# A three-stage fused kernel: a new order of VectorE's and ScalarE's steps in its last stage

**Trace summary.** One profiled execution on the slowest core, in us unless ns is written; L12 is line 12 of the kernel. 1 busy time (PEld: TensorE's weight loads), 2 busy tenths in 40 slices (PEclk: granted clock), 3 DMA queues, 4 the chain that ended last, 5 costly groups with the idle time before them and its releaser, 6 DMA issues. The chain is left out here.

```text
span 853.6 us, 15487 instructions
## 1 busy us (share of the span) xinstructions
PE 802.4 (94%) x5654; PEld 700.6 (82%) x5654; DVE 588.0 (69%) x1254; ACT 419.3 (49%) x753; POOL 40.1 (5%) x48
## 2 busy tenths in 40 slices
PE   8999969899999999999998998999899998998998
PEld 6679759598898979798996886978779687796976
DVE  3766555557667575758888788587876878669683
ACT  3664242433525262532636647365564555546563
POOL 4342020010000000000000000000000000000000
PEclk9999989989999999999999999999999999999999
DMA  9862615835435362222452120121210212102101
GB/s 311 276 230 57 238 76 169 298 86 223 148 98 182 78 240 70 83 57 98 164 228 98 50 95 31 35 97 50 98 50 12 97 49 97 49 13 97 49 1 61
DMA packets 35001, 96.86 MB, mean 113 GB/s; under 512 B 2738, under 2 KB 9106, under 8 KB 30228
## 3 DMA queue, kind: packets, MB, share of 16 engines
q1 hardware_dynamic: 33476, 90.09, 31.0%
q10 hardware_dynamic: 1488, 6.30, 2.0%
HBM read 66.11 MB, written 30.28 MB: 113 GB/s over the span
## 5 line engine op out<-in xcount | busy, mean ns | idle before, releaser
L627 PE MATMUL ps<-w_in_split,v_hg_split 128*128 128x512 f32 x832 | 209.6, 398 | 24.7 <-DVE v_hg_split L1295 17.4
L627 PEld LDWEIGHTS ps<-w_in_split,v_hg_split 128*128 128x128 f32 x832 | 151.4, 188 | 77.0 <-DVE v_hg_split L1295 38.9
L451 PE MATMUL ps<-w_sp_split,v_hg_split 128*128 128x288 f32 x896 | 120.4, 295 | 1.7 <-DVE w_sp_split L1121 1.3
L451 PEld LDWEIGHTS ps<-w_sp_split,v_hg_split 128*128 128x128 f32 x896 | 119.2, 188 | 2.1 <-issue 1.5
L451 PE MATMUL ps<-x_operand_split,w_in_split 128*128 128x288 f32 x768 | 105.5, 298 | 2.6 <-ACT work L709 2.6
L451 PEld LDWEIGHTS ps<-x_operand_split,w_in_split 128*128 128x128 f32 x768 | 103.1, 189 | 5.2 <-ACT work L709 3.3
L482 PE MATMUL ps<-w_in_split,x_operand_split 128*128 128x512 f32 x384 | 93.5, 396 | 0.0
L915 ACT ACTIVATE work<-work 128x576 f32<-128x576 f32 x64 | 44.0, 687 | 94.0 <-DVE work L1284 94.0
L482 PEld LDWEIGHTS ps<-w_in_split,x_operand_split 128*128 128x128 f32 x384 | 70.4, 188 | 20.9 <-issue 6.1
L1244 DVE TENSOR_TENSOR h_and_sums<-work,ps 128x288 f32<-128x288 f32 x64 | 27.5, 453 | 71.7 <-PE ps L619 39.4
L1244 DVE TENSOR_TENSOR h_and_sums<-h_and_sums,ps 128x288 f32<-128x288 f32 x160 | 67.1, 448 | 7.7 <-PE ps L619 7.4
(11 more groups left out here) (125 smaller groups left out, 1101.7 us busy)
## 6 DMA issues: line engine op xcount, KB each, us to landing
kv_raw<-kv_main_dram SPq DMA_DIRECT2D x8, 2048.0 KB, 10.2
q_raw<-q_T_dram SPq DMA_DIRECT2D x8, 1152.0 KB, 7.1
operand_scratch<-t_then_s SPq DMA_DIRECT2D x8, 1152.0 KB, 5.3
operand_raw<-operand_scratch SPq DMA_DIRECT2D x8, 1152.0 KB, 5.4
sq_then_r<-r_scratch SPq DMA_DIRECT2D x14, 576.0 KB, 6.0
operand_scratch<-work SPq DMA_DIRECT2D x24, 288.0 KB, 2.6
operand_more_raw<-operand_scratch SPq DMA_DIRECT2D x8, 864.0 KB, 7.1
w_out_split_scratch<-v_hg_split ACTq DMA_DIRECT2D x2, 2048.0 KB, 10.5
```

What stands on the lines that cost most here:

```text
L451: last = pe.matmul(pair[bank][:, c, :], st, mo[:, c * HALF:(c + 1) * HALF], start=(n == 0), stop=(n == len(steps) - 1))
L627: last = pe.matmul(PS[:, ROW_BANK[i], :], x, wout2[:, w, F_ORDER[e], :], start=(e == 0 and n == 0), stop=(e == FT - 1 and n == len(PASSES) ...
```

**Old kernel.**

| | before |
|---|---|
| time, median of 3 runs | 854.7 us |
| the profiled execution: time / span | 855.42 / 853.6 us |
| TensorE (PE) busy in the span | 802.4 us (94%) |
| weight loads (PEld) busy | 700.6 us (82%) |
| VectorE (DVE) busy | 588.0 us (69%) |
| ScalarE (ACT) busy | 419.3 us (49%) |
| GpSimd (POOL) busy | 40.1 us (5%) |
| mean granted TensorE clock | 0.992 |

**Task.**

```python
kv = np.einsum('bhsd,bhse->bhde', k, v)
out = np.einsum('bhsd,bhde->bhse', q, kv)
x = out / np.sqrt(np.mean(out * out, -1, keepdims=True) + 1e-06) * g_norm   # heads side by side: (8, 576, 512)

h = np.maximum(x @ w_in, 0.0)
u, v = h[..., :512], h[..., 512:]
v_n = (v - mean(v)) / np.sqrt(var(v) + 1e-06)
v_s = np.einsum('ts,bsd->btd', w_spatial, v_n) + b_spatial[None, :, None]
x = (u * v_s) @ w_out

h = np.maximum(x @ w_in2, 0.0)                       # inner width 1024
conv = w[0] * shift(h, +1) + w[1] * h + w[2] * shift(h, -1)   # along the sequence, zero at the ends
return (h * 1.0 / (1.0 + np.exp(-conv))) @ w_out2
```

**Modification.** In the second phase, the order of VectorE's and ScalarE's steps is laid out anew; `sum_u2_c11` becomes two steps, and its wait on the engine's own earlier sums goes back one more sum. ScalarE's copies of a group's first product stand ahead of a sigmoid where they stood behind one or more. The blocks T1 and T3 change places in the operands' layout, so that the first four products find their operands in the first of the two loads. In the first phase's batches 1 and 2, w_out2's split moves: the high parts (ScalarE) from the v stage to a place between two steps of the u stage, the low parts from GpSimd to VectorE, ahead of the first gate. VectorE's bodies 1 and 2 come out of the loop for it.

```diff
--- before.py
+++ after.py
@@ -59,7 +59,7 @@
 
 BLK = 2 * HALF
 A11, A12, A22, S1, S2, S3, S4 = range(7)
-B11, B21, T2, T3, T1, T4, B22 = range(7)
+B11, B21, T2, T1, T3, T4, B22 = range(7)
 PRODUCTS = [(A11, B11), (S2, T2), (A12, B21), (S1, T1), (S4, B22), (S3, T3), (A22, T4)]
 NPROD = len(PRODUCTS)
 GROUPS = FT // 2
@@ -160,7 +160,7 @@
             return two_m[:, :, l * HALF:(l + 1) * HALF]
 
         TB = sb("t_then_s", [P, MT * S])
-        t_raw = {k: TB[:, i * BLK:(i + 1) * BLK] for i, k in enumerate((T2, T3, T1, T4))}
+        t_raw = {k: TB[:, i * BLK:(i + 1) * BLK] for i, k in enumerate((T2, T1, T3, T4))}
         s_raw = [TB[:, i * 2 * F1:(i + 1) * 2 * F1].rearrange("p (j n) -> p j n", j=2) for i in (0, 1)]
         rest_sb = TB[:, 0:M]
         o = 1024 + 2 * S
@@ -385,14 +385,6 @@
                 else:
                     pool.tensor_tensor(wspB[0:REST, :], sp_raw[0:REST, j, :], wspA[0:REST, :].bitcast(F32),
                                        ALU.subtract).then_inc(s_sp_lo, 1)
-            for f in range(FT):
-                pool.wait_ge(s_wo2_hi, f + 1)
-                if f:
-                    pool.wait_ge(s_wo2, f)
-                pool.tensor_tensor(wo2_lo[:, f % MT, :], wo2_raw[:, f % MT, :], wo2_hi[:, f % MT, :].bitcast(F32),
-                                   ALU.subtract).then_inc(s_wo2, 1)
-
-
         @block.tensor
         def _(pe):
             def kv_product(a):
@@ -750,11 +742,8 @@
                     if ahead and i in (0, 2):
                         o_copy(b + 1, i + 1)
                         square(b + 1, i + 1)
-                    if isinstance(b, int) and b in (1, 2):
-                        if i == 0:
-                            wo2_load(b - 1)
-                        else:
-                            wo2_split(b - 1, i - 1)
+                    if i == 0 and isinstance(b, int) and b in (1, 2):
+                        wo2_load(b - 1)
                 u_relu(b, 0)
                 if first:
                     sp_hi(3)
@@ -763,6 +752,9 @@
                 if ahead:
                     u_relu(b, 1)
                     v_hi(b, NT - 1)
+                    if isinstance(b, int) and b in (1, 2):
+                        for f in range(MT):
+                            wo2_split(b - 1, f)
                     u_relu(b, 2)
                     u_relu(b, 3)
                     if isinstance(b, int) and b in (1, 2):
@@ -935,51 +927,50 @@
                 first_copy(b, 0)
                 h_relu(b, 0)
                 tap1(b, 0)
-
                 h_relu(b, 1)
                 first_copy(b, 1)
                 tap1(b, 1)
                 sigmoid(b, 0)
+                h_hi(b, odd, 0)
                 h_relu(b, 2)
-                sigmoid(b, 1)
-
                 tap1(b, 2)
                 first_copy(b, 2)
-                h_hi(b, odd, 0)
+                sigmoid(b, 1)
                 h_relu(b, 3)
                 tap1(b, 3)
+                h_hi(b, odd, 1)
+                h_relu(b, 4)
                 sigmoid(b, 2)
-                h_relu(b, 4)
-
                 first_copy(b, 3)
-                h_hi(b, odd, 1)
+                tap1(b, 4)
                 h_relu(b, 5)
-                tap1(b, 4)
+                h_hi(b, odd, 2)
+                h_relu(b, 6)
                 sigmoid(b, 3)
-                h_relu(b, 6)
-
-                h_hi(b, odd, 2)
                 tap1(b, 5)
                 h_relu(b, 7)
+                h_hi(b, odd, 3)
                 sigmoid(b, 4)
-                h_hi(b, odd, 3)
                 tap1(b, 6)
+                h_hi(b, odd, 4)
                 sigmoid(b, 5)
-                h_hi(b, odd, 4)
                 tap1(b, 7)
-                sigmoid(b, 6)
-                h_hi(b, odd, 5)
-                sigmoid(b, 7)
                 if ahead:
                     operand_hi(b + 1, 0)
                     operand_hi(b + 1, 1)
-                h_hi(b, odd, 6)
+                h_hi(b, odd, 5)
+                sigmoid(b, 6)
                 if ahead:
                     operand_hi(b + 1, 2)
+                    operand_hi(b + 1, 3)
+                h_hi(b, odd, 6)
+                sigmoid(b, 7)
+                if ahead:
+                    operand_hi(b + 1, 4)
                 h_hi(b, odd, 7)
                 if ahead:
-                    for k in range(3, NPROD):
-                        operand_hi(b + 1, k)
+                    operand_hi(b + 1, 5)
+                    operand_hi(b + 1, 6)
                 for i in range(FULL):
                     act.wait_ge(s_out, b * FULL + i + 1)
                     act.wait_ge(s_od[i], DMA * b)
@@ -1031,7 +1022,7 @@
                 dve.wait_ge(s_std, a + 1)
                 if isinstance(a, int) and a == 1:
                     dve.wait_ge(s_rP, MT)
-                if not isinstance(a, int):
+                if not isinstance(a, int) or a > 1:
                     dve.wait_ge(s_rst, (a - 1) * 4 * DMA)
                 dve.reciprocal(r0[:, :], std[:, :]).then_inc(s_nr, 1)
                 dve.wait_ge(s_nr, a * 4 + 1)
@@ -1062,6 +1053,10 @@
                     dve.wait_ge(s_xr0, a + 1)
                     dve.tensor_tensor(x_rest[:, :, REST:P], o_T[:, :, FULL * P:S], x_rest[:, :, 0:REST].bitcast(F32),
                                       ALU.subtract).then_inc(s_xr, 1)
+
+            def wo2_low(h, f):
+                dve.wait_ge(s_wo2_hi, h * MT + f + 1)
+                dve.tensor_tensor(wo2_lo[:, f, :], wo2_raw[:, f, :], wo2_hi[:, f, :].bitcast(F32), ALU.subtract).then_inc(s_wo2, 1)
 
             def v_stats(b, i):
                 n = P if i < FULL else REST
@@ -1115,11 +1110,14 @@
                     if i:
                         v_lo(b, i - 1)
                     v_normalise(b, i)
-                v_lo(b, NT - 1)
                 if isinstance(b, int) and b == 0:
                     dve.wait_ge(s_b_hi, 1)
                     dve.tensor_tensor(wspB[96:97, :], b_raw[96:97, :], wspB[96:97, :].bitcast(F32),
                                       ALU.subtract).then_inc(s_b, 1)
+                v_lo(b, NT - 1)
+                if isinstance(b, int) and b in (1, 2):
+                    for f in range(MT):
+                        wo2_low(b - 1, f)
                 if not ahead:
                     combine_weights()
                 gate(b, 0)
@@ -1231,7 +1229,9 @@
             x_lo(0, 3)
 
             body(0, True)
-            with dve.Fori(1, B - 1) as b:
+            body(1, True)
+            body(2, True)
+            with dve.Fori(3, B - 1) as b:
                 body(b, True)
             body(B - 1, False)
 
@@ -1246,11 +1246,14 @@
             def own_sum(b, g, n):
                 dve.wait_ge(s_sum, b * PER_BATCH + g * NPROD + n)
 
-            def sum_u2_c11(b, g):
+            def sum_u2(b, g):
                 dve.wait_ge(s_x1, b * GROUPS + g + 1)
                 if g or not (isinstance(b, int) and b == 0):
-                    own_sum(b, g, 6 - NPROD)
+                    own_sum(b, g, 5 - NPROD)
                 add(b, g, u2, x1[g % 2], 1, 1)
+
+            def sum_c11(b, g):
+                dve.wait_ge(s_x1, b * GROUPS + g + 1)
                 add(b, g, h_block(g, 0), x1[g % 2], 2, 2)
 
             def sum_u4(b, g):
@@ -1296,7 +1299,8 @@
 
             def body2(b, odd, ahead):
                 first = isinstance(b, int) and b == 0
-                sum_u2_c11(b, 0)
+                sum_u2(b, 0)
+                sum_c11(b, 0)
                 if first:
                     t_a(B - 1)
                 sum_u4(b, 0)
@@ -1308,57 +1312,69 @@
                     t_c(B - 1)
                 sum_c22(b, 0)
                 sum_c21(b, 0)
-
-                sum_u2_c11(b, 1)
                 tap0(b, 0)
+                tap2(b, 0)
+                sum_u2(b, 1)
+                sum_c11(b, 1)
+                tap0(b, 1)
                 sum_u4(b, 1)
-                tap2(b, 0)
+                mul(b, 0)
                 sum_c12(b, 1)
                 sum_u3(b, 1)
-                tap0(b, 1)
+                tap2(b, 1)
                 sum_c22(b, 1)
                 sum_c21(b, 1)
-                tap2(b, 1)
-
-                sum_u2_c11(b, 2)
-                mul(b, 0)
+                h_lo(b, odd, 0)
+                sum_u2(b, 2)
+                tap0(b, 2)
+                sum_c11(b, 2)
                 sum_u4(b, 2)
-                tap0(b, 2)
+                mul(b, 1)
                 sum_c12(b, 2)
                 sum_u3(b, 2)
-                h_lo(b, odd, 0)
+                tap2(b, 2)
                 sum_c22(b, 2)
                 sum_c21(b, 2)
-                tap2(b, 2)
-
-                sum_u2_c11(b, 3)
-                mul(b, 1)
+                h_lo(b, odd, 1)
+                sum_u2(b, 3)
+                tap0(b, 3)
+                sum_c11(b, 3)
                 sum_u4(b, 3)
-                tap0(b, 3)
+                mul(b, 2)
                 sum_c12(b, 3)
+                tap2(b, 3)
                 sum_u3(b, 3)
-                h_lo(b, odd, 1)
```

(36 more changed lines are left out.)

**Predicted.** The prediction took VectorE's order to hold up TensorE in the second phase, with TensorE setting the pace afterwards. Sum: 854.7 - 46 (second phase) + 6 (waits) - 2 (split) = 813 us, 8 times in 10 between 804 and 830.

**After the run.**

| | before | after |
|---|---|---|
| time, median of 4 runs | 854.89 us (854.34 to 855.13) | 795.28 us (794.56 to 795.93) |
| the profiled execution: time / span | 855.42 / 853.6 us | 794.56 / 792.5 us |
| TensorE busy in the span | 802.4 us (94%) | 781.0 us (99%) |
| VectorE busy in the span | 588.0 us (69%) | 584.9 us (74%) |
| mean granted TensorE clock | 0.992 | 1.000 |

A forecast was written before the change was run, and what follows sets the result against it.

The forecast's parts named there:

- the second phase was held up by VectorE's order, not by its amount of work: Second phase: reordering VectorE's unchanged work, partly idle in product stages, should end it some 6 us earlier in each batch.
- The 49.5 us that the prediction gives as TensorE's wait: Second phase, w_out2 stage: TensorE waits for VectorE's low parts, 49.5 us in all over the phase.
- TensorE then sets the pace, with 92.8 us for two batches: Second phase: TensorE becomes the limit, two batches needing 92.8 us against 104.4; 11.6 us for each of four pairs, 46 us.
- The floor: Second phase, TensorE's least time for two batches: 2 x 22.3 + 2 x 21.4 + 5.35 = 92.8 us.
- The allowance of 0.8 us of waits in each batch: Second phase: waits left because VectorE and ScalarE have little slack in the last steps, 6 us in all.
- a copy behind a sigmoid was part of the lost time: Second phase: the last group's sums waited 1.62 us for ScalarE's first-product copy, behind a sigmoid and a relu.
- the one wait of 1.62 us that was named: Second phase: wait of the last group's sums for ScalarE's copy of that group's first product, 1.62 us.
- the new order sends the copies ahead: Second phase: copies go ahead, a multiplication and a low part precede the last sums; VectorE ends some 6 us earlier.
- the split's move gives back 2 us: First phase: taking w_out2's split out of the v stage may give back 2 us.
- TensorE's idle time of 6.7 us in a stretch of 56 us: First phase, a batch that splits w_out2: TensorE idled 6.7 of 56 us, the basis for giving back 2 us.
- it might come out slower because VectorE's early taps wait for ScalarE and hold the banks: Second phase: first taps wait for ScalarE's relus, holding PSUM banks; 1.6 us more each batch, 867 us; slower chance 0.03.

**Why the prediction was wrong in size, and in the second phase right in mechanism.**

The time fell by 59.6 us, from 854.89 to 795.28, where 42 us were forecast. Two causes make it up. The new order of VectorE's and ScalarE's steps in the second phase gave 41.4 us: TensorE no longer waits there, and two batches take 93.84 us in place of 104.40. The move of w_out2's split in the first phase gave 18.3 us (that move alone took the kernel from 854.97 to 836.7 us), where 2 were forecast.

- **That the second phase was held up by VectorE's order, not by its amount of work: right.** Before, VectorE was busy for 14.3 us of a 22.3 us product stage and then for 24.97 of the 26.99 us in which TensorE multiplies by w_out2. After, with the same work, it is busy for 19.3 us of either stage, and TensorE never waits for it in a steady batch. So 5 us of its work moved in each batch, where 6 were forecast. The 49.5 us that the prediction gives as TensorE's wait add the idle time of matmuls (15.2) and of their loads (34.3), which overlap; the sum does not use them.
- **That TensorE then sets the pace, with 92.8 us for two batches: right, 1 us short.** Two batches take 93.84 us, of 104.40 before, and TensorE is busy in all of it. The floor was 1 us low mostly because 24 matmuls by w_out2 take 5.45 us (21.80 for 96), not the 5.35 of their loads. The allowance of 0.8 us of waits in each batch was not needed: the steady batches have none. Forecast for the phase was 46 - 6 = 40 us, measured 41.4; that the two are so near is in part luck, since the floor counted 4 us of gain too much over the phase and the allowance 6 us too little.
- **That a copy behind a sigmoid was part of the lost time: right, and bigger than the one wait of 1.62 us that was named. That the new order sends the copies ahead: right for one copy only.** In the kernel before, VectorE's last step in the second and in the third group of sums was tap2; the sigmoid on ScalarE waited for it, the copy stood behind the sigmoid and one more step, and the next sum, VectorE's very next step, needed the copy. VectorE's waits for the copies came to 32.3 us over the phase. With these two copies alone put ahead in the kernel before, it took 829.41 us, 25.6 us less. But the change puts only the third group's copy ahead of its sigmoid; the fourth group's, the one with the wait of 1.62 us, stays behind it. What ends that wait is VectorE's new order, which puts other work (a group's last sums, a low part) between tap2 and the next group's first sum. With the second and third group's copies behind their sigmoids in the kernel after, so that no copy was ahead of a sigmoid that it stood behind before, two batches still took 93.84 us, and the kernel 798.18 us: 38.5 of the 41.4 us without the copies. The two remedies overlap; their gains can't be added up. How the 41.4 us divide among the other parts of the new order stays open.
- **That the split's move gives back 2 us: this is the step that failed.** It gave 18.3 us, nine times as much. The prediction took TensorE's idle time of 6.7 us in a stretch of 56 us around one of the two batches and counted 2 us, with no reason given for the share. It overlooked what the trace had. There are two such batches. A batch without the split took 47.04 us and the two with it 57.77 and 54.18, which is 17.9 us and could have been read off directly: 12.5 us of it idle time of TensorE, and 5.4 us more busy time for the same products. The second part no idle time shows; the stretch's own row hinted at it with a granted clock of 0.94, and behind the two halts the clock was 0.60 over 4 us and 0.55 to 0.59 over 8 us. The cause was a load asked for one v step ahead of its use: ScalarE waited 10.97 and 6.66 us for it, with the relu that frees TensorE's bank behind it. With the split left in its place and on its engines, but one batch behind its load, the kernel took 838.25 us, so 16.7 of the 18.3 us are that wait and the slow clock that follows it.
- **That it might come out slower because VectorE's early taps wait for ScalarE and hold the banks: did not happen.** In the steady batches of the kernel after, VectorE waits for nothing but TensorE's products.

**What to carry to other kernels.**

Compare the same batch with and without the thing that a change moves, cut at the same instruction, before pricing it by idle time: a stretch at a low clock looks full (here TensorE was busy for 4.00 of 4 us at a granted clock of 0.60). A step that waits for a load in an engine's fixed order holds up everything behind it, so put it where its data has long landed, or ask a batch earlier. Where one engine hands a result to another and takes the answer as its very next step, the whole round trip is lost; other work between the two hides it as well as a quicker answer does.

**What was not expected of the hardware.**

GpSimd's subtractions of the split held VectorE up although the two instructions share no data. In the kernel before, a multiplication of one column, which takes 0.16 us elsewhere, took 0.83 us while GpSimd worked, and ended just behind it (0.98 us in the other batch). The timeline of the kernel before, with the same step an earlier time:

```profile
116.61 0.16 DVE L1090 TENSOR_TENSOR vrs<-vr,vrf 128x1 f32<-128x1 f32 x1
...
119.71 1.28 POOL L392 TENSOR_TENSOR v_hg_split<-w_out_raw,v_hg_split 128x512 fp32r<-128x512 f32 x1 [1.15 <-ACT v_hg_split L796]
...
120.18 0.83 DVE L1090 TENSOR_TENSOR vrs<-vr,vrf 128x1 f32<-128x1 f32 x1 [0.19 <-DVE vrf L1088]
```

GpSimd's instruction ended at 119.71 + 1.28 = 120.99 us, VectorE's at 120.18 + 0.83 = 121.01. The Trainium skill ("SBUF — State Buffer", "SBUF: two separate sides") says that a VectorE operation with two SBUF inputs and a GpSimd operation that reads SBUF take turns on a shared port pair, and that the one that comes second is held for the whole of the other's instruction; these rows agree. It cost little here: the batches that split on GpSimd, without the wait for the load, were 0.6 to 0.7 us longer than the others, and this is at most a part of that.
